# A second up product moved ahead of P4 and P2 in each step of a Strassen-style MLP

**Trace summary.** How to read it: one execution, slowest core, us unless ns; L and a number is a source line. 1 busy time by engine, 2 the same in 40 slices (tenths; PEclk the granted TensorE clock), 3 DMA queues, 4 the chain that set the end, 5 groups by cost and what they waited for, 6 DMA issues and landing times.

```text
span 510.6 us, 9942 instructions
## 1 busy us (share of the span) xinstructions
PE 498.2 (98%) x3540; PEld 427.3 (84%) x3541; DVE 353.2 (69%) x833; ACT 308.4 (60%) x648; POOL 86.3 (17%) x139
## 2 busy tenths in 40 slices
PE   8999999999999999999999999999999999999995
PEld 3777777756999989999789888998988898989985
DVE  5788878858651555567877888688666568666665
ACT  4788777711441444465676777675666676656563
POOL 7000000002111111118623222005100000300001
PEclk9999999999999999999999999999999999999999
DMA  8399788831596499997920000002100000200002
GB/s 210 112 319 336 255 289 276 303 126 31 205 344 231 165 350 345 372 357 255 358 84 0 1 1 1 2 0 104 63 0 2 2 0 1 82 1 2 0 1 82
DMA packets 41286, 72.36 MB, mean 142 GB/s; under 512 B 4052, under 2 KB 11476, under 8 KB 41236
## 3 DMA queue, kind: packets, MB, share of 16 engines
q1 hardware_dynamic: 36002, 61.22, 34.5%
q0 software_dynamic: 2320, 7.60, 4.6%
q10 hardware_dynamic: 2914, 2.90, 1.6%
HBM read 57.56 MB, written 14.16 MB: 140 GB/s over the span
## 4 chain that ended last, share of the span: by engine, by line
PE 81%; DVE 8%; ACT 4%; DMA 3%; issue 2%; SPq 0%; DVEq 0%; POOLq 0%; ACTq 0%; POOL 0%
PE ps_sum L2171 18%; PE ps_h L2079 11%; PE ps_g L2152 8%; PE ps_y L1817 8%; PE ps_g L2159 7%; PE ps_g L2153 7%; PE ps_qk L1838 4%; PE ps_turn L1868 4%; PE ps_pv L1900 4%; DMA up_w<-in_moe_w 3%; PE ps_pv L1881 2%; PE ps_pv L1914 1%; DVE acts L1653 1%; PE ps_pv L1843 1%; ACT below_zero L1152 1%
## 5 line engine op out<-in xcount | busy, mean ns | idle before, releaser
L1167 ACT ACTIVATE a_hi<-acts 128x512 fp32r<-128x512 f32 (+1 forms) x71 | 49.3, 700 | 44.0 <-DVE acts L1659 24.5
L2152 PE MATMUL ps_g<-x_hi,in_hi 128*128 128x512 f32 x184 | 72.8, 396 | 1.5 <-ACT row_sb L1196 1.1
L2153 PE MATMUL ps_g<-x_hi,in_lo 128*128 128x512 f32 x184 | 72.2, 392 | 0.0
L1653 DVE SCALAR_TENSOR_TENSOR acts<-below_zero,acts 128x512 f32<-128x512 f32 x48 | 35.3, 735 | 49.1 <-ACT below_zero L1152 49.1
L1672 DVE TENSOR_TENSOR a_lo<-acts,a_hi 128x512 fp32r<-128x512 f32 (+1 forms) x71 | 56.8, 807 | 14.5 <-ACT a_hi L1167 13.6
L2079 PEld LDWEIGHTS ps_h<-xg_t,up_w 128*128 128x128 f32 x576 | 65.5, 192 | 1.3 <-DMA up_w<-in_moe_w 0.5
L2079 PE MATMUL ps_h<-xg_t,up_w 128*128 128x128 f32 x576 | 66.0, 275 | 0.1
L1004 ACT ACTIVATE prob<-prob,low 128x288 f32<-128x288 f32 (+1 forms) x96 | 48.2, 504 | 19.9 <-DVE low L1312 19.9
L2171 PE MATMUL ps_sum<-t_hi,a_hi 128*128 128x256 f32 x192 | 54.5, 284 | 0.4 <-DVE a_lo L1672 0.2
L2171 PE MATMUL ps_sum<-t_lo,a_hi 128*128 128x256 f32 x192 | 54.3, 283 | 0.0
L2171 PE MATMUL ps_sum<-t_hi,a_lo 128*128 128x256 f32 x192 | 54.3, 283 | 0.0
(11 more groups left out here) (236 smaller groups left out, 1097.0 us busy)
## 6 DMA issues: line engine op xcount, KB each, us to landing
raw<-in_moe_w SPq DMA_DIRECT2D x16, 1024.0 KB, 8.1
up_w<-in_moe_w SPq DMA_DIRECT2D x16, 1024.0 KB, 10.5
in_raw<-in_moe_w_in SPq DMA_DIRECT2D x4, 1024.0 KB, 11.8
out_t<-in_moe_w_out SPq DMA_DIRECT2D x4, 1024.0 KB, 9.8
rows<-zeros SPq DMA_DIRECT2D x2, 1792.0 KB, 11.7
v_pair<-in_v SPq DMA_DIRECT2D x8, 384.0 KB, 5.6
rows<-x_tok SPq DMA_DIRECT2D x6, 512.0 KB, 7.1
k_pair<-in_k SPq DMA_DIRECT2D x7, 432.0 KB, 4.6
```

Of the source, the lines that this page charges most:

```text
L1167: act.activation(a_hi[:, TO[part], :], acts[:, FROM[part], :], ACT.Copy).then_inc(a_hi_done[part], 1)
L1653: dve.scalar_tensor_tensor(out=g, in0=below_zero[:], scalar=1.0, in1=g, op0=ALU.subtract, op1=ALU.add).then_inc(g_ready, 1)
L2152: pe.matmul(to, high[:, c, :], x_hi[:, c, :], start=(c == 0), stop=False)
L2153: pe.matmul(to, low[:, c, :], x_hi[:, c, :], start=False, stop=False)
```

**Old kernel.**

| what | before |
|---|---|
| median of three runs | 513.24 us |
| the profiled execution's own time | 512.45 us |
| its span in the profile | 510.6 us |
| TensorE busy over the span | 498.2 us (98%) |
| VectorE busy | 353.2 us (69%) |
| ScalarE busy | 308.4 us (60%) |
| share of the up products (ps_g) in the chain that ended last | 8% + 7% + 7% |
| share of the Strassen products (ps_sum) in that chain | 18% |
| granted TensorE clock in all 40 slices | 0.9 or more of full speed |
| stretch 450.00 to 460.50 us: TensorE, VectorE, ScalarE busy | 10.50, 6.56, 6.61 us |

**Computes.**

```python
def _moe2_ref(x, w_in, w_out):
    h = x @ w_in                       # 1536x512 @ 512x2048
    g = np.where(h > 0.0, h, 1.0 * (np.exp(np.minimum(h, 0.0)) - 1.0))   # ELU
    return (g @ w_out).astype(np.float32)   # 1536x2048 @ 2048x512
```

**Change tried.** P1 and P7 of the step before stay between the two up products. P4, and the half of P2 that stood there in steps without transposes, now stand behind the second up product, P2's first half directly ahead of its second. `early_done` is still raised by P4. No matmul is added, removed or changed in shape.

```diff
-            def early(s, turning):
+            def first_two(s):
                 tb, p = divmod(s, FP)
                 if tb == 0:
                     pe.wait_ge(out_low, p + 1)
...
                 last = product(s, P7)
                 if p == FP - 1:
                     last.then_inc(first_summed, 1)
+
+            def middle(s, turning):
                 pe.wait_ge(a_lo_done[1], s + 1)
                 room(s, 1)
                 product(s, P4).then_inc(early_done, 1)
                 if not turning:
                     room(s, 2)
                     product(s, P2, (0,))
...
                 up(s, 0)
                 turning = turns_beside(s) is not None
                 if s:
-                    early(s - 1, turning)
+                    first_two(s - 1)
                 up(s, 1)
                 if s:
+                    middle(s - 1, turning)
                     late(s - 1, turning)
-            early(STEPS - 1, False)
+            first_two(STEPS - 1)
+            middle(STEPS - 1, False)
             late(STEPS - 1, False)
```

**Predicted.** TensorE was taken to bound the MLP (plain step 10.52 us). Plain steps and block ends 5 less slack, three turning steps 3, five others 0.1 to 0.2 each, tail 0.8: roughly 8 us more, 521.5 us, range 515.5 to 525.

**Outcome.**

| | before | after |
|---|---|---|
| median | 513.44 us (4 runs, 512.01 to 513.7) | 524.03 us (4 runs, 523.45 to 524.44) |
| span of the profiled execution | 510.6 us | 521.6 us |

What follows compares the result with a forecast made beforehand.

Steps and rivals of the forecast that it cites:

- Nothing to gain: Plain step on TensorE: no matmul goes away, so the change gains only where TensorE waits, and that is little.
- The short gap: Between the up products: 12 down matmuls (1.43 us) are left instead of 21; the clear at 1.12 us alone still fits.
- The late signal: Behind P4: signal 4.9 us after the first up product's end, not 2.14; second clear at +6.1, not +5.3.
- the loop: Plain step, ScalarE and TensorE: clear, up product, P4, high parts and 5.25 us back close at 11.05 us against 10.52.
- Plain steps and block ends: About nine plain transitions and two block ends: TensorE waits 0.5 us x 10 = 5, less some slack.
- Three turning steps of the first block: First block, ScalarE already late: second clear goes from 4.96 to about 6.1 us, near 1 us each, together 3.
- The five other turning steps: Remaining turning steps: may lose 0.1 to 0.2 us each.
- The tail: Kernel's end: the last clear comes about 0.8 us later behind its up product, and the tail hangs on it.
- The rival on the other side: ScalarE's idle 1.22 us absorbs the signal, unseen slack, tail 1 us shorter: about 512 us; faster by over 0.3% 5%.

**Why the prediction was right, and where its terms were off.**

**The main cause.** The change moved no work and cost 10.6 us (524.03 against 513.44 us) because the signal that P4 raises now stands behind the second up product. ScalarE takes its operations in program order, and the one that waits for that signal stands just ahead of the one that clears the up products' bank for the next step. That closes a loop of 11.16 us in a plain step (second up product 3.03, P4 0.73, signal and high parts 1.15, second clear to next first clear 5.14, first clear 1.11 us), where TensorE needs 10.52 us. With TensorE's new order kept and only ScalarE's second clear put ahead of the waiting operation the kernel took 512.53 us beside 511.97 us of the kernel before: nearly all of the cost went. With P4 kept between the up products and only P2's half moved it took 511.65 us beside the same 511.97. And with every matmul left in its old place, and the signal alone raised behind the second up product, it took 537.58 us.

The Trainium skill, "Trainium Architecture — The Big Picture", section Inside one NeuronCore, says that each engine has its own instruction stream and that they meet only through semaphores. The traces agree, and show the price of it: ScalarE sat idle 3.23 us before the high part in a plain step, and the bank clear that stood behind it started 6.02 us after the step's first clear, while the reordered kernel started it at 4.24 us, released by the matmuls themselves.

**Nothing to gain.** The prediction held that TensorE is already gapless in a plain step, so that moving matmuls can win only little. For a plain step this was right: 10.52 us before, all of it TensorE in the chain. The idle time that could be won was elsewhere: with P1 put ahead of the first up product, P7 and P4 between the two and P2 behind, the second up product also comes earlier but the signal is early; that took 510.53 us beside 511.97.

**The short gap is not the cost.** The prediction said that 12 matmuls (1.43 us) still cover a clear of 1.12 us. Right: that same kernel, with 12 matmuls in the gap and the signal ahead of the second up product, has plain steps of 10.56 us. Nor does a wide gap protect: with all 21 matmuls in the gap and the signal six matmuls behind the second up product the kernel took 537.58 us. With 21 matmuls in the gap and the signal raised by the 11th matmul of the second up product, plain steps stayed at 10.52 us and the whole took 518.2 us beside 512.25. There the first clear ended about 1.8 us after the first up product, later than the 1.43 us that 12 matmuls cover, and the 21 matmuls covered it. But the loop was shorter too, so the gap's own part is not shown.

**The late signal and the loop.** The prediction put the high part at +5.0 us and the second clear at +6.1 us, counted from the end of the first up product. They came at 5.61 and 6.67 us. The two figures hold to a tenth only when counted from the first clear (4.96 and 6.02 us), which itself starts 0.65 us after that end. The prediction placed the signal at 4.9 us by adding up TensorE's work, without the wait that its own loop then puts before the second up product; it came at 5.5 us. The loop as such was right: put at 11.05 us, measured 11.16. The second up product took 3.03 us in it after its wait, not 2.77 (its first matmul counts 0.50 us in the chain, the next ones 0.23), and the stretch from second to next first clear 5.14 us, not 5.25.

**The count.** The total came out near (521.5 us said, 524.03 measured), with terms that were off. The terms named add up to about 9.5 us, from which slack was taken off to reach 8; part of the agreement is luck, since one term was several times too small, and the span up to step 2 came out 1.21 us shorter, which no term had. The figures below are sums of differences between the ends of TensorE's first up products, with those between ScalarE's first clears in brackets where they differ.

- Plain steps and block ends: ten losses of 0.5 us, 5 in all, less slack. Five plain steps lost 0.63 to 0.68 us each and two nothing to speak of (0.03 and 0.04); the steps around the two block ends lost 0.76 us per end. Together 4.82 us (6.09): near in sum, with fewer steps and more in each.
- Three turning steps of the first block, already late, at 1 us each, together 3: they lost 1.11, 1.05 and 0.45 us, 2.61 together.
- The five other turning steps at 0.1 to 0.2 us: the term that failed most. They lost 3.41 us together (2.12), 0.93 in the first block's first and 0.44 to 1.08 in each of the second block's. The prediction gave no loop for them. The transposes wait for the second clear, and they and P3 stand between it and the next up product. So these steps have a loop of their own, through TensorE's whole order.
- The tail at 0.8 us: 1.37 (0.75).

The lines for the turning steps, chain of the kernel after:

```profile
408.95 0.50 ACT acts L1148
...
409.58 0.63 PE ps_g L2125 x4
410.21 0.71 PE ps_sum L2171 x6
...
410.99 0.47 PE ps_g L2152
```

TensorE's four transposes (L2125) start only when the clear has ended, and 1.41 us pass from there to the next up product. From one high part (407.31 us in that chain) to the next (418.98) it is 11.67 us, where such a step took 11.24 us before. In the kernel before, the transposes started in TensorE's own turn, directly behind a matmul.

**The rival on the other side** was that ScalarE's idle time absorbs the late signal, that the loop has unseen slack and that the tail gets 1 us shorter. It failed. The high part came 1.98 us later behind the first clear than before. The idle time that could take this up was not the 1.22 us ahead of the high part but the 1.11 us ahead of the second clear. That was used up, and the second clear still came 0.78 us later behind the first. The tail grew.

**What to carry to other kernels.**

When a product is moved behind another on a saturated engine, follow the signal that it raises: find the first operation on another engine that waits for it, and everything that stands behind that operation in that engine's order, above all one that frees a buffer. Add up the loop from that signal round to itself and compare it with the step of the saturated engine; here 11.16 against 10.52 us decided it in the plain steps. Do this for each kind of step, since another kind can close another loop. Where such a loop binds, swapping two operations on the waiting engine can be worth as much as the order on the busy one: it took the same TensorE order from 524.03 us (kernel before: 513.44) to 512.53 us (kernel before, timed beside it: 511.97).

**What the runs showed that I had not expected.**

- After a wait, the first matmul of an up product counts 0.50 us in the chain, against 0.23 us when it follows another: a stall costs 0.27 us more than the wait that the profile shows (0.34 us), once per step. In TensorE's own timeline about 0.1 us of this is a longer first matmul (0.50 us, not 0.40); the rest is that no matmul ahead overlaps it any more. The granted clock was 0.9 of full speed or more in every slice, so these rows show no clock change beside it.
- In step 10, behind the start of a block, ScalarE fell back 0.7 us and TensorE lost only 0.04 us. A table by one engine's marks can put a loss in a step where the saturated engine did not have it.
- With P1 put ahead of the first up product and all of P2 behind the second, the kernel was 0.3% faster than before (510.53 us beside 511.97). Its turning steps of the second block took 43.78 us for four, against 44.96: the small wait of TensorE for the copied rows (0.08 us and a first matmul of 0.47 us) is gone there; P1's six matmuls stand in between.
